# Reordered loads and steps of the first batch in a fused attention, token-mixing and MLP kernel

**Profiler page.** One profiled execution on the slowest core, in us unless ns is written; L12 is line 12 of the kernel. 1 busy time (PEld: TensorE's weight loads), 2 busy tenths in 40 slices (PEclk: granted clock), 3 DMA queues, 4 the chain that ended last, 5 costly groups with the idle time before them and its releaser, 6 DMA issues.

```text
span 808.2 us, 13338 instructions
## 1 busy us (share of the span) xinstructions
PE 761.2 (94%) x4937; PEld 733.9 (91%) x4937; DVE 404.4 (50%) x767; ACT 292.3 (36%) x473; POOL 124.8 (15%) x99
## 2 busy tenths in 40 slices
PE   3767789999999999999999999998999999999998
PEld 2456689999999999999999999997999999999998
DVE  3778256475246465247466241256436436437414
ACT  5645135444125444125354121236333333332321
POOL 0463000000000000000000000002542342342330
PEclk9879899999999999999999999999899999999999
DMA  9994504232014332013310018003101301301201
GB/s 168 229 271 64 74 17 76 63 69 51 11 31 67 71 68 50 11 32 59 79 40 1 11 40 312 19 11 113 35 20 40 117 19 39 117 19 39 79 1 59
DMA packets 123730, 54.42 MB, mean 67 GB/s; under 512 B 104000, under 2 KB 121664, under 8 KB 123680
## 3 DMA queue, kind: packets, MB, share of 16 engines
q1 hardware_dynamic: 120224, 48.97, 27.9%
q10 hardware_dynamic: 3456, 4.72, 1.7%
HBM read 44.24 MB, written 9.44 MB: 66 GB/s over the span
## 4 chain that ended last, share of the span: by engine, by line
PE 86%; DVE 6%; DMA 2%; ACT 2%; issue 2%; SPq 1%; POOLq 0%; DVEq 0%; ACTq 0%
PE bank L978 21%; PE bank L980 21%; PE bank L979 21%; PE bank L1040 5%; PE bank L1021 3%; DMA gate_raw<-in_f_logit_dram 2%; PE bank L1036 2%; PE bank L1005 2%; PE bank L1059 2%; PE bank L1046 2%; PE bank L1134 2%; PE bank L1014 1%; PE bank L1068 1%; PE bank L996 1%; DVE decay L747 1%
## 5 line engine op out<-in xcount | busy, mean ns | idle before, releaser
L548 POOL TENSOR_TENSOR zf<-xa,sincos 128x384 f32<-128x384 f32 x48 | 49.2, 1047 | 599.1 <-PE bank L980 489.2
L978 PE MATMUL bank<-uth,w1h 128*128 128x384 f32 x288 | 101.1, 351 | 2.9 <-DVE x_out L828 1.7
L978 PE MATMUL bank<-w2h,hh 128*128 128x384 f32 x288 | 101.3, 352 | 0.0
L978 PE MATMUL bank<-zh,wth 128*128 128x384 f32 x288 | 100.2, 348 | 0.0
L980 PE MATMUL bank<-zh,wtl 128*128 128x384 f32 x288 | 97.3, 338 | 0.0
L980 PE MATMUL bank<-uth,w1l 128*128 128x384 f32 x288 | 97.2, 338 | 0.0
L979 PE MATMUL bank<-zl,wth 128*128 128x384 f32 x288 | 97.1, 337 | 0.0
L979 PE MATMUL bank<-utl,w1h 128*128 128x384 f32 x288 | 97.0, 337 | 0.0
L980 PE MATMUL bank<-w2h,hl 128*128 128x384 f32 x288 | 96.7, 336 | 0.0
L979 PE MATMUL bank<-w2l,hh 128*128 128x384 f32 x288 | 96.5, 335 | 0.0
L619 ACT ACTIVATE hh<-bank 128x384 fp32r<-128x384 f32 x96 | 46.9, 488 | 130.6 <-PE bank L980 130.4
(11 more groups left out here) (119 smaller groups left out, 1389.9 us busy)
## 6 DMA issues: line engine op xcount, KB each, us to landing
f_in<-in_f_logit_dram SPq DMA_DIRECT2D x24, 192.0 KB, 3.7
q_in<-in_q_dram SPq DMA_DIRECT2D x24, 192.0 KB, 3.3
k_in<-in_k_dram SPq DMA_DIRECT2D x24, 192.0 KB, 4.0
v_in<-in_v_dram SPq DMA_DIRECT2D x24, 192.0 KB, 3.6
gate_raw<-in_f_logit_dram SPq DMA_DIRECT2D x4, 1152.0 KB, 11.4
w_raw<-in_moe_w_ch_dram SPq DMA_DIRECT2D x6, 768.0 KB, 6.3
x_spill<-x_out ACTq DMA_DIRECT2D x24, 192.0 KB, 1.9
xa<-x_spill SPq DMA_DIRECT2D x24, 192.0 KB, 3.0
```

What stands on the lines that cost most here:

```text
L548: ins = pool.tensor_tensor(zf[:, k % 2, i, :], xa[:, k % C, :], sincos[k % 2][:, i, :], ALU.mult)
L978: pe.matmul(out_ap, wh, xh, start=start, stop=False)
```

**Timings so far.**

- time, median of 3 runs: 809.31 us (805.67 to 810.76)
- profiled execution: 809.83 us, span 808.2 us
- TensorE busy: 761.2 us, 94%
- VectorE, ScalarE, GpSimd busy: 404.4, 292.3, 124.8 us
- moved by DMA in the first 95 us: 15.28 MB; engines busy from 2.5 to about 70 us
- TensorE busy in 0-50, 50-100, 100-140 us: 28.3, 37.6, 37.3 us
- query+key transposes begin, chunks 1 to 5: 26.7, 40.7, 57.7, 70.5, 78.9 us
- lead steps begin: 91.3 us
- first MLP matmul: 104.3 us

**Task.**

```python
B, H, S, D = 4, 8, 768, 48          # d_model 384, rank 32
f = sigmoid(f_logit)
for t in range(S):                  # gated linear attention
    state = f[:, :, t, :, None] * state + einsum('bhd,bhe->bhde', k[:, :, t], v[:, :, t])
    y[:, :, t] = einsum('bhd,bhde->bhe', q[:, :, t], state)
x = y as (B, S, 384)
u = x + (x.T @ U @ V).T             # mixing over tokens, rank 32
x = u + relu(u @ w_ch1) @ w_ch2     # 384 -> 1536 -> 384
theta = x @ w_theta
u = x + w_tok_r @ (x * cos(theta)) + w_tok_i @ (x * sin(theta))
out = u + relu(u @ w_ch)
```

**Change tried.**

- SP loads all six chunks of batch 0 first, with the first gate load ahead of the last chunk, then the other gates (each in a buffer of its own), U and V, w_ch1 and w_ch2.
- In `ALONE` the step A of chunk c is issued ahead of y of chunk c-1; ACT keeps the old order, with a wait for the state product ahead of the copy of the keys. The scores have two buffers.
- The gate exponentials and sums move from chunks 0 to 3 to the end of batch 0's attention.
- POOL makes only the high part of w_ch1; its low part is made on DVE, two thirds behind the flag computation and one behind the first lead step. w_ch2 is split on POOL in twelve pieces after the attention of batch 0, and PE waits for it at the first down step.

```diff
-ALONE = list(ATTENTION)
+ALONE, ALONE_ACT = list(ATTENTION), list(ATTENTION)
...
-    ALONE += [("qk", _c)] + _l + _k + _y + [("A", _c)] + _n + _f
+    ALONE += [("qk", _c)] + _l + _k + [("A", _c)] + _y + _n + _f
+    ALONE_ACT += [("qk", _c)] + _l + _k + _y + [("A", _c)] + _n + _f
...
-GATE_EXP = {("A", _a): _a for _a in range(B)}
-GATE_SUM = {("G", 2 + _a): _a for _a in range(B)}
+GATE_EXP = {("A", 3): [0], ("y", 4): [1], ("A", 5): [2], ("y", 5): [3]}
+GATE_SUM = {("A", 4): [0], ("y", 4): [1], ("y", 5): [2, 3]}
...
-            scores = sb("scores", [P, 2, NP, P], FP32, one)
+            scores = [sb("scores0", [P, 2, NP, P], FP32, one)]
...
-                gate_raw = sb("gate_raw", [RP, H, RT * D], FP32, raw)
+                gate_raw = [sb(f"gate_raw{n}", [RP, H, RT * D], FP32, raw) for n in range(B)]
...
 # SP
             load_chunk(0, 0)
             load_chunk(0, 1)
+            for c in range(2, C - 1):
+                load_chunk(0, c)
+            load_gate(0)
+            load_chunk(0, C - 1)
+            for a in range(1, B):
+                load_gate(a)
             for n in range(3):
                 sp.dma_start(uw[:, :, n, :], U.rearrange("(c p) r -> p c r", p=P)).then_inc(s_uw, 16)
                 sp.dma_start(vw_raw[n * R:(n + 1) * R, :], V).then_inc(s_v3, 16)
-            for a in range(B):
-                if a > 0:
-                    sp.wait_ge(act_gate, a)
-                sp.dma_start(gate_raw[:, :, :], f_logit[a].rearrange("h (p t) d -> p h (t d)", p=RP)
-                             ).then_inc(s_gate, 16)
-                load_chunk(0, 2 + a)
-                if a < 3:
-                    ks = slice(a * KF // 3, (a + 1) * KF // 3)
-                    sp.dma_start(w1_raw[:, a, :], w_ch1[a * P:(a + 1) * P, :]).then_inc(s_w1[a], 16)
-                    sp.dma_start(w2_raw[:, ks, :], w_ch2.rearrange("(k p) n -> p k n", p=P)[:, ks, :]
-                                 ).then_inc(s_w2[a], 16)
+            for n in range(3):
+                load_w1(n)
+            for n in range(3):
+                ks = slice(n * KF // 3, (n + 1) * KF // 3)
+                sp.dma_start(w2_raw[:, ks, :], w_ch2.rearrange("(k p) n -> p k n", p=P)[:, ks, :]
+                             ).then_inc(s_w2[n], 16)
...
 # POOL, ahead of the flag
             for n in range(3):
-                for i, (raw_w, high, low, loaded) in enumerate((
-                        (w1_raw[:, n, :], w1h[:, n, :], w1l[:, n, :], s_w1[n]),
-                        (w2_raw[:, ks, :], w2h[:, ks, :], w2l[:, ks, :], s_w2[n]))):
-                    pool.wait_ge(loaded, 16)
-                    pool.tensor_copy(high, raw_w).then_inc(pool_wh, 1)
-                    pool.wait_ge(pool_wh, 2 * n + i + 1)
-                    pool.tensor_tensor(low, raw_w, high.bitcast(FP32), ALU.subtract).then_inc(pool_w, 1)
+                pool.wait_ge(s_w1[n], 16)
+                pool.tensor_copy(w1h[:, n, :], w1_raw[:, n, :]).then_inc(pool_w1h, 1)
...
             first(0)
+            for n in range(3):
+                pool.wait_ge(s_w2[n], 16)
+                for k in range(n * KF // 3, (n + 1) * KF // 3):
+                    pool.tensor_copy(w2h[:, k, :], w2_raw[:, k, :]).then_inc(pool_wh, 1)
+                    pool.wait_ge(pool_wh, k + 1)
+                    pool.tensor_tensor(w2l[:, k, :], w2_raw[:, k, :], w2h[:, k, :].bitcast(FP32), ALU.subtract
+                                       ).then_inc(pool_w, 1)
...
 # ACT
                 elif kind == "A":
                     act.wait_ge(pe_kb, C * a + c + 1)
+                    if isinstance(a, int) and c > 0:
+                        act.wait_ge(pe_s, c)
                     act.activation(kback[:, :, :], pairs(bank_kb), ACT.Copy).then_inc(act_kb, 1)
...
-            for step in ALONE:
-                attention(0, step)
-                if step == ("y", 0):
+            for step in ALONE_ACT:
+                if step == ("y", C - 2):
                     act.wait_ge(s_v3, 48)
                     act.activation(vw[:, :], vw_raw[:, :], ACT.Copy).then_inc(act_v3, 1)
-                if step in GATE_EXP:
-                    gate_exp_of(GATE_EXP[step])
+                attention(0, step)
+                for a in GATE_EXP.get(step, []):
+                    gate_exp_of(a)
...
 # DVE
+            def w1_low(n):
+                dve.wait_ge(pool_w1h, n + 1)
+                dve.tensor_tensor(w1l[:, n, :], w1_raw[:, n, :], w1h[:, n, :].bitcast(FP32), ALU.subtract
+                                  ).then_inc(dve_w1, 1)
...
-                if step == ("y", 1):
+                if step == ("A", C - 1):
                     dve.wait_ge(act_v3, 1)
                     dve.tensor_tensor(vw[2 * R:R3, :], vw_raw[2 * R:R3, :], vw[2 * R:R3, :].bitcast(FP32),
                                       ALU.subtract).then_inc(dve_v3, 1)
...
+            most_of_all()
+            w1_low(0)
+            w1_low(1)
...
             for step in LEAD:
                 lead(0, step)
+                if step == ("h", 0):
+                    w1_low(2)
...
 # PE
+                    if step == DN[0][0]:
+                        pe.wait_ge(pool_w, KF)
...
-            pe.wait_ge(pool_w, 6)
+            pe.wait_ge(dve_w1, 3)
```

More of the change, by code:

```diff
@@ L53 @@
         ATTENTION += [("qk", _c)] + _y + _l + [("A", _c)] + _f + _k + _n
-    ALONE += [("qk", _c)] + _l + _k + _y + [("A", _c)] + _n + _f
+    ALONE += [("qk", _c)] + _l + _k + [("A", _c)] + _y + _n + _f
+    ALONE_ACT += [("qk", _c)] + _l + _k + _y + [("A", _c)] + _n + _f
 ATTENTION += [("y", C - 1)]
 ALONE += [("y", C - 1)]
+ALONE_ACT += [("y", C - 1)]
 ATTENTION_KINDS = ("f", "G", "L", "K", "N", "qk", "A", "y")
-GATE_EXP = {("A", _a): _a for _a in range(B)}
-GATE_SUM = {("G", 2 + _a): _a for _a in range(B)}
+GATE_EXP = {("A", 3): [0], ("y", 4): [1], ("A", 5): [2], ("y", 5): [3]}
+GATE_SUM = {("A", 4): [0], ("y", 4): [1], ("y", 5): [2, 3]}
 LEAD_AT = [[("h", 0)], [("h", 1)], [("v", 0), ("v", 1)], [("t", 0)], [("v", 2), ("t", 1)], [("t", 2)], [], [], []]
@@ L224, in program @@
             w1h = sb("w1h", [P, KD, FF], F32R, one)
+            with ExitStack() as raw:
+                w1_raw = sb("w1_raw", [P, KD, FF], FP32, raw)
             w1l = sb("w1l", [P, KD, FF], F32R, one)
             w2h = sb("w2h", [P, KF, DM], F32R, one)
+            with ExitStack() as raw:
+                w2_raw = sb("w2_raw", [P, KF, DM], FP32, raw)
             w2l = sb("w2l", [P, KF, DM], F32R, one)
@@ L255, in program @@
                 hl = sb("hl", [P, KF, TT], F32R, mlp)
+                scores.append(sb("scores1", [P, 2, NP, P], FP32, mlp))
             with ExitStack() as raw:
-                gate_raw = sb("gate_raw", [RP, H, RT * D], FP32, raw)
+                gate_raw = [sb(f"gate_raw{n}", [RP, H, RT * D], FP32, raw) for n in range(B)]
                 gate_exp = sb("gate_exp", [RP, H, RT * D], BF16, raw)
-                w1_raw = sb("w1_raw", [P, KD, FF], FP32, raw)
-                w2_raw = sb("w2_raw", [P, KF, DM], FP32, raw)
             with ExitStack() as gen:
@@ L323, in program @@
         s_w2 = [sem(f"w2_loaded{n}") for n in range(3)]
-        pool_wh, pool_w = sem("pool_weights_hi"), sem("pool_weights_lo")
+        pool_wh, pool_w = sem("pool_w2_hi"), sem("pool_w2_lo")
+        pool_w1h, dve_w1 = sem("pool_w1_hi"), sem("dve_w1_lo")
         pe_r, pe_kb, pe_y, pe_s, pe_m = (sem(n) for n in (
@@ L333, in program @@
         s_x2 = [sem(f"x2_stored{n}") for n in range(NXS)]
-        s_gate, act_gate, pe_sum, dve_most, pe_most = (sem(n) for n in (
-            "gate_loaded", "act_gate_bf16", "pe_decay_sums", "dve_most", "pe_most_transposed"))
+        s_gate = [sem(f"gate_loaded{n}") for n in range(B)]
+        act_gate, pe_sum, dve_most, pe_most = (sem(n) for n in (
+            "act_gate_bf16", "pe_decay_sums", "dve_most", "pe_most_transposed"))
         dve_flag = sem("dve_general_flag")
@@ L393, in _, with load_w1, load_gate @@
             load_chunk(0, 1)
+            def load_w1(n):
+                sp.dma_start(w1_raw[:, n, :], w_ch1[n * P:(n + 1) * P, :]).then_inc(s_w1[n], 16)
+            def load_gate(a):
+                sp.dma_start(gate_raw[a][:, :, :], f_logit[a].rearrange("h (p t) d -> p h (t d)", p=RP)
+                             ).then_inc(s_gate[a], 16)
+            for c in range(2, C - 1):
[4 more added lines that the diff above has]
+                load_gate(a)
             for n in range(3):
@@ L413, in _ @@
                 sp.sem_inc(g_out_free, 1)
-                sp.wait_ge(pool_w, 6)
                 with sp.Fori(0, B * NP) as g:
@@ L511, in _ @@
             for n in range(3):
-                ks = slice(n * KF // 3, (n + 1) * KF // 3)
-                for i, (raw_w, high, low, loaded) in enumerate((
-                        (w1_raw[:, n, :], w1h[:, n, :], w1l[:, n, :], s_w1[n]),
-                        (w2_raw[:, ks, :], w2h[:, ks, :], w2l[:, ks, :], s_w2[n]))):
-                    pool.wait_ge(loaded, 16)
```

(46 more changed lines are left out.)

**Outcome.** Change in run time: +3.4%.

The changed kernel took 837.27 us, median of 4 runs (835.91 to 837.80), against 810.03 us before (805.67 to 813.12): a ratio of 1.034, with a 95% interval of 1.031 to 1.037. The forecast was 812 us, 800 to 820.

A forecast was written before the change was run, and what follows sets the result against it. The prediction took batch 0's serial loop and gate tail to set the time: flag about 2 us later, plus about 1 us for the w_ch2 split, sum +3 us, hence 812 us, 800 to 820 with 8 in 10.

The forecast's parts named there:

- Now VectorE waits for the outputs of c-1 before it touches chunk c+1, so these add up: Batch 0's loop: outputs and state product, 3.6 us, no longer overlap VectorE's gate work but add to the other steps.
- With gaps 11.5 us a chunk: Batch 0's loop: serial steps and gaps take 11.5 us a chunk, giving chunk 5 at 72 us instead of 80.
- The flag comes at about 91.5 us: End of batch 0 alone: after outputs and gate exponentials and sums, the general-path decision comes 2 us later than before.
- three gates behind the loop: Batch 0's tail: three exponentials of 2.77 us, with a sum of 1.5 to 2.7 us between each.
- Chunks first and no early weight splits take both off the path: Batch 0's loads and splits: removes chunk spacing of 8 to 17 us and VectorE stalls beside POOL from the path.
- The w_ch2 split beside the lead, "about 1 us more": After batch 0's attention: about 15 us of POOL splitting stalls the lead's VectorE steps, costing about 1 us.
- The w_ch1 low parts did hide behind the h matmuls: After the flag: making the w_ch1 low parts was to hide behind the 7 us of h matmuls.

**Why the prediction was wrong.**

The forecast was no change (812 us); the kernel became 3.4% slower (837.3 us against 810.0). The main cause: from 37 us to the flag nearly every matmul of the part in which batch 0 is alone ran at the lower of TensorE's two clocks, 1.2 and not 2.4 GHz, and so took nearly twice what the forecast had priced. Between 20 us and the flag the same 373 matmuls kept TensorE busy 75.0 us instead of 51.8, at a mean granted clock of 0.55 instead of 0.88. With 30 transposes of no use added in each chunk the clock stayed at 1.00 up to 70 us, and the same changed kernel took 817.0 us, 20 us less. That the clock was low for want of TensorE work while VectorE has its turn is what this points to; but the order is not the only thing that decides it. With the gates' loads, exponentials and sums moved into the loop, the new order ran its scores and outputs at the full clock from 44 to 77 us, and with the order alone put back a run of 826 us still had outputs at half clock.

Point by point:

- **"Now VectorE waits for the outputs of c-1 before it touches chunk c+1, so these add up": right.** With the transfers, the gate sums and the weights laid out so that hardly anything waits for a load, the new order against the old one is 818.2 against 798.5 us, 19.7 us. With the change's own loads it was 16 us (821.4), with the gates' loads in pairs behind chunks 2 and 3 and their sums in the loop 23.5, with each gate's load behind a chunk's 26, and set into the kernel before by itself the new order made that 14.6 us slower. In the first of these pairs 13.5 of 22 us on the way to the flag were matmuls taking longer and 8.5 were idle time, so the serial steps cost time by themselves too.
- **"With gaps 11.5 us a chunk": the step that failed.** The forecast added up one turn of the loop, from one chunk's keys back and scores to the next's, at 11.5 us. As a sum of serial steps that was right: with the clock held up by added transposes turns took 11.6, 12.6 and 11.3 us. But in the changed kernel, behind a first turn of 11.4, they took 16.3, 17.3 and 17.3 us, as keys back and scores took 3.1 us and not 1.8, outputs and state product 7.1 and not 3.6. The forecast took each duration from stretches of the kernel before where the matmuls ran at full clock, and did not ask what the clock would be in a loop in which TensorE waits for VectorE every turn. So VectorE had the query and key products of chunk 5 ready at 88.7 us; 72 were forecast.
- **"The flag comes at about 91.5 us": the same error, in the tail.** From the products of chunk 5 to the flag 19.5 us were forecast and 29.2 passed. The parts were named rightly (exponentials of 2.8 us in turn with sums, and the outputs of two chunks; two of the three exponentials stood in the chain), but the sums took 2.7 us each, the top of the range given, and the outputs of a chunk 5.3, where the last ones ahead of the flag had taken 2.9 in the kernel before. The forecast did not price what such a tail costs against sums in the loop: moved into the loop again, with the old order, they give back 15 to 20 us (818.5 against 798.5 us).
- **A term was left out**: the forecast counts three gates behind the loop and puts the fourth at nothing. It is the first gate, in the loop. Its exponential stands on ScalarE ahead of the exponential of chunk 5's gates, put that off from 65.0 to 67.7 us and made the turn 1.0 us longer; its sum stood in the chain of the next turn with 2.65 us.
- **"Chunks first and no early weight splits take both off the path": right in sign.** The weights behind the chunks and the late splits, with the old order and the sums in the loop, gave 798.5 us, 12.7 us less than before. There the gates' loads stand among the chunks' and not behind them, so it is not the forecast's load order that was tried. A gain was there; the order and the tail, 19.7 and 15 to 20 us, ate more than it: if they simply add, the three make a loss of 22 to 27 us, and 27.2 were measured.
- **The w_ch2 split beside the lead, "about 1 us more": wrong, it cost nothing.** The lead took 12.9 us against 13.1 before, with POOL busy for 12.3 of them. VectorE's steps there read the accumulator and one buffer each, and kept their time (`utl` 0.56 us beside POOL's subtraction, as before); the 3.71 us that `excess` took in the kernel before was an operation on two buffers in SBUF. The Trainium skill, "GPSIMD Engine Reference", section "1. Specifications", says just this: the interface that GpSimd shares with VectorE is contended when a VectorE instruction has two SBUF inputs. These two measurements agree with it. In the changed lead it is mostly GpSimd that gave way: while VectorE made the last low part of w_ch1 from two buffers in SBUF (124.45 to 126.43 us), a subtraction of GpSimd took 2.38 us, where the others took 0.99.
- **The w_ch1 low parts did hide behind the h matmuls**, as forecast: 3.41 us for two of them from 118.0, while the first `h` took until 124.

The Trainium skill, "TensorE: Matmul & The Clock Gate", section "HAM oscillation — how this bites in real kernels", describes a loop of short bursts of matmuls with waits between them in which every burst starts at half clock. This kernel's trace has that form: one or two waits of 1.6 to 2.7 us in a turn, and a granted clock of 0.50 in most stretches. That page puts the waits of its example on transfers; here they are on VectorE: from 26 us to the flag no transfer stands in the chain.

What stays open: what of the 19.7 us would remain with the clock at 1.00 throughout. With the added transposes both orders gave the same total (817.0 and 817.5 us), but there the old order's loop was still shorter (turns of 10.9 us against 11.3 to 12.6) and lost it again in the tail, so that does not answer it. What makes the clock fall in one layout and not in another was not found either. An order with VectorE's gate work ahead of the state of c-1 was tried twice, both times behind late loads, and its own worth is not known; two undisturbed turns of it took 10 us.

**What to carry to other kernels.**

When a reordering makes one engine wait for another in turn, do not price TensorE's steps only at the clock that they had in the old trace. Take the durations also from a stretch of that trace where it had stood idle, and let the two sums be the ends of the range:

```profile
18.69 2.08 PE L1021 MATMUL bank<-qd,kd 64*128 64x128 f32 x16
```

These are the score matmuls of chunk 0 in the kernel before, behind 5.1 us of idle time and 1.1 us of transposes; those of chunk 1 took 1.16 us. On the engine that carries the loop (here VectorE, 7.3 us of work a chunk), work that needs nothing new belongs ahead of a wait for TensorE; no run here tests this cleanly. Keep small independent work such as gate sums in the gaps, not at the end (15 to 20 us). In a queue that issues in program order, a load that waits for nothing must stand ahead of one that does: one load order cost 28 us against another with the same work (832.1 and 804.2 us).

**What the runs showed of the hardware.**

- Full activity did not by itself bring the clock back at once. In the kernel after, TensorE was busy in 9.77 of 10 us from 40 to 50 us, and the granted clock was 0.50; with the old order and with the gates' loads and sums in the loop it was busy in 8.38 of the same 10 us and had 1.00. Matmuls at half clock fill twice the time, so a high busy share in the profile is no sign of a high clock. The section "What's actually happening" of the same Trainium skill page has the clock go up after a short spell of busy time; this trace does not bear that out for that stretch.
- The granted-clock column is not enough by itself: it reads 1.00 between 10 and 20 us of the kernel before, where the sixteen score matmuls of chunk 0 took 2.08 us, as long as those of the changed kernel at 0.50 (2.08 us, from 55.26). The busy times of the same matmuls are the safer measure.
- The same kernel can fall to either side from run to run: with the order put back alone its runs went from 813.4 us at a mean clock of 0.975 to 826.5 us at 0.959, whereas with transposes added to it ten runs lay within 2.7 us (816.1 to 818.8).
- 180 transposes whose result nobody reads made one kernel 20 us faster and another, 804.2 us without them, 14 us slower.
